# Half batches as the unit of work: four heads by 384 tokens in a slot

## The edit

The unit of work becomes half a batch, 384 tokens. A slot is four heads by 384 tokens, so a unit has two slots and a batch still four; a group (`HG` heads, 768 columns) takes the place of one head in the score steps. The phase product at the end of the first half is kept in `bp` for each quad of heads, and `phase_start` copies it in front of the scan of the second half (the scan has 33 places a head, place 0 being the carry). The state is kept in `ST` and goes on into the second half. Two slots run alone at the start, then 14 run beside the MLP of the unit before (twelve in the loop, two behind it), and one MLP tile stays at the end. `first` is called for each unit and transposes three blocks. The last slot prepares no further slot.

```diff
-NC = S // CH
+UT = 384
+UNITS = S // UT
+NU = UT // CH
+HQ = 4
+QUADS = H // HQ
+SLOTS = UNITS * QUADS
 HP = 2
+HG = HQ // HP
+NC = HG * NU
+J = 12
+NB = UT // J
+NE = NB + 1
+EARLY = QUADS
...
+        def phase_start(eng, link, gate, b, p):
+
+            if not is_early(b, p):
+                eng.wait_ge(u_ready, per_slot(b, p, 1, 1 - QUADS))
+                eng.sem_inc(gate, 1)
+            W = bp[:, quad_of(p)]
+            link(eng.tensor_copy(W[:, :, 0:HQ], W[:, :, P:P + HQ] if unit_of(p) else bp_one[:]))
...
                 elif a[0] == "T":
...
-                    dst = (KT, MT, QT)[i // 3][:, :].rearrange("e (n j) -> e n j", j=J)
-                    src = tr[i % 2][0:E2, :].rearrange("e (j n) -> e n j", j=4)
-                    nc.scalar.copy(dst[:, :, (i % 3) * 4:(i % 3) * 4 + 4], src).then_inc(tr_drained[i % 2], 1)
+                    dst = (KT, MT, QT)[i // 3][:, :].rearrange("e (h n j) -> e h n j", h=HQ, j=J)
+                    src = tr[i % 2][0:E2, :].rearrange("e (j n h) -> e h n j", j=4, h=HQ)
+                    nc.scalar.copy(dst[:, :, :, (i % 3) * 4:(i % 3) * 4 + 4], src).then_inc(tr_drained[i % 2], 1)
...
-            def first(b):
+            def first(b, p):
...
-                for n in range(NC):
+                for n in range(NU):
...
             with pe.Fori(0, B - 1) as b:
-                first(b)
-                for p in range(PAIRS):
-                    slot(b, p, MOE_FILLS[p])
-            first(B - 1)
-            for p in range(PAIRS):
-                slot(B - 1, p, MOE_FILLS[p], False)
+                for p in range(EARLY, EARLY + SLOTS):
+                    slot(b, p, MOE_FILLS[p % QUADS])
+            for p in range(EARLY, SLOTS):
+                slot(B - 1, p, MOE_FILLS[p % QUADS])
+            first(B - 1, SLOTS)
+            for f in range(FILLS):
+                moe_fill(B - 1, TILES - 1, f)
...
+                    for n in range(0 if carry else 1, NU - 1 if carry else NU):
+                        link(b, p, nc.vector.tensor_tensor(ST_tmp[:], ST[:, q, (n - 1) % NU],
+                                                           T[:, :, n:n + 1].to_broadcast([E2, HQ, D]), ALU.mult))
+                        after = ST[:, q, n].rearrange("e (g h) d -> e g h d", g=HP)
+                        link(b, p, nc.vector.tensor_tensor(after, grouped, upd[:, :, :, n, :], ALU.add))
```

More of the change, by code:

```diff
@@ L40 @@
 TOK = 384
-TILES = S // TOK
+TILES = UNITS
 LEVELS = 8
@@ L57 @@
 TR_K, TR_Y = 11, 14
-TR_PAIR = 8
-TR_X = 3
-SC_PAIR = 9
+TR_SLOT = 8
+TR_X = (2, 1)
+SC_SLOT = 9
+EARLY = QUADS
 LAG = 1.15
-N_DVE, N_DVE_PHASE, N_TURN, N_CHAIN = 18, 9, 38, 23
+N_DVE, N_DVE_PHASE, N_TURN, N_CHAIN = (14, 13), 9, 39, 24
 AHEAD = ("a0", "d0", "d1")
@@ L188, in program, with unit_of, quad_of, has @@
         o_sent = [sem(f"o_sent{i}") for i in range(2)]
[L192 to L196, removed]
+        def unit_of(p):
+            return p // QUADS % UNITS
+        def quad_of(p):
+            return p % QUADS
+        def has(b, p, a):
+            norm = isinstance(a, str) and a not in ("end", "U")
+            return not (isinstance(b, int) and norm and p + (a in AHEAD) + 1 >= SLOTS)
+        def is_early(b, p):
+            return isinstance(b, int) and b == 0 and p < EARLY
         def second(b, p):
-            return is_early(b) and p < PAIRS and p % 2 == 1
+            return is_early(b, p) and p == 1
         def un_of(b, p):
@@ L205, in k2_of @@
         def k2_of(b, p):
-            return k2_early if is_early(b) and p < PAIRS else k2
+            return k2_early if is_early(b, p) else k2
         def wait(eng, s, value):
@@ L211, in wait, with ended @@
                 eng.wait_ge(s, value)
+        def ended(b, p, i):
+            return isinstance(b, int) and b == B - 1 and (p, i) > (SLOTS - 1, TR_PRE)
         def tr_value(b, p, i):
@@ L236, in last_y @@
         def last_y(eng, b, p):
[L238 to L243, removed]
+            if isinstance(b, int) and b == 0 and p == 0:
                 return
[L246 to L249, removed]
+            for f in (TR_Y, TR_Y + 1):
+                eng.wait_ge(tr_filled[f % 2], tr_value(b, p - 1, f))
         def level_view(ap, h):
@@ new lines, in normalise, with scan @@
+        def normalise(eng, link, gate, q):
+            W, t = bp[:, q], bp_tmp
+            link(eng.tensor_tensor(t[:, 0:2], W, W, ALU.mult))
+            link(eng.tensor_tensor(t[:, 0], t[:, 0], t[:, 1], ALU.add))
+            eng.sem_inc(gate, 1)
+            link(eng.tensor_scalar(t[:, 0], t[:, 0], -0.5, 1.5, ALU.mult, ALU.add))
+            link(eng.tensor_tensor(W, W, t[:, 0:1].to_broadcast([D, 2, NE * HQ]), ALU.mult))
+        def scan(eng, link, d, q):
+            W, t0, t1 = bp[:, q], bp_tmp[:, 0:2], bp_tmp[:, 2:4]
+            lo, n = d * HQ, (NE - d) * HQ
+            eng.tensor_tensor(t0[:, :, lo:], W[:, :, lo:], W[:, 0:1, 0:n].to_broadcast([D, 2, n]), ALU.mult)
+            link(eng.tensor_tensor(t1[:, :, lo:], W[:, :, lo:], W[:, 1:2, 0:n].to_broadcast([D, 2, n]), ALU.mult))
+            eng.tensor_tensor(W[:, 0, lo:], t0[:, 0, lo:], t1[:, 1, lo:], ALU.subtract)
+            last = eng.tensor_tensor(W[:, 1, lo:], t0[:, 1, lo:], t1[:, 0, lo:], ALU.add)
+            if 2 * d < NE:
@@ L336, in load_kq @@
             def load_kq(b, p):
-                load(b, p, kn[:], k, ld_k, per_pair(b, p, 1, 0))
-                load(b, p, qn[:], q, ld_q, per_pair(b, p, 1, 0))
+                load(b, p, kn[:], k, ld_k, per_slot(b, p, 1, 0))
+                load(b, p, qn[:], q, ld_q, per_slot(b, p, 1, 0))
             def load_v(b, p):
[L341 to L349, removed]
+                src = v.rearrange("b h (u n s) d -> u s (b h) n d", u=UNITS, s=CH)[unit_of(p)]
+                rows = [src[:, bass.ds(b * H + (p // SLOTS * H + quad_of(p) * HQ + h), 1)].rearrange(
+                    "s o n d -> s (o n) d") for h in range(HQ)]
+                if p > 0:
+                    for f in (TR_Y, TR_Y + 1):
+                        sp.wait_ge(tr_filled[f % 2], tr_value(b, p - 1, f))
+                        sp.sem_inc(sp_gate, 1)
+                for h in range(HQ):
+                    dst = vc[:, h // HG, h % HG * NU:(h % HG + 1) * NU, :]
+                    sp.dma_start(dst, rows[h]).then_inc(ld_v, 16)
+            load_a(0, 0)
+            load_kq(0, 0)
+            load_a(0, 1)
+            load_v(0, 0)
             for dst, src in ((wg_sb, wg), (wv_sb, wv), (wo_sb, wo), (w3_sb[0], w1), (w3_sb[1], w2), (w3_sb[2], w3),
@@ L352, in _ @@
                 sp.dma_start(dst[:], src.rearrange("(c x) f -> x c f", x=P)).then_inc(ld_w, 16)
-            for p in range(PAIRS):
-                load_kq(-1, p + 1)
-                if p + 2 <= PAIRS:
-                    load_a(-1, p + 2)
+            for p in range(EARLY):
+                load_kq(0, p + 1)
+                if p + 2 <= EARLY:
+                    load_a(0, p + 2)
                 if p > 0:
-                    load_v(-1, p)
+                    load_v(0, p)
             with sp.Fori(0, B - 1) as b:
-                for p in range(PAIRS):
+                for p in range(EARLY, EARLY + SLOTS):
                     load_a(b, p + 1)
@@ L363, in _ @@
                     load_v(b, p)
-            load_a(B - 1, 1)
+            load_a(B - 1, EARLY + 1)
+            load_kq(B - 1, EARLY + 1)
+            load_v(B - 1, EARLY)
+            load_v(B - 1, EARLY + 1)
         @block.tensor
@@ L377, in moe_fill @@
                         last = nc.tensor.matmul(mo[bank][:, 0:TOK], w[:, c, g * P:(g + 1) * P],
-                                                xT[:, c, x0:x0 + TOK], start=c == 0, stop=c == KM - 1)
+                                                xT[:, c, :], start=c == 0, stop=c == KM - 1)
                 elif f < F_W:
@@ L403, in step @@
                 if a == "bp":
-                    pe.wait_ge(local_ready, per_pair(b, p + 1, 1, 1))
+                    pe.wait_ge(local_ready, per_slot(b, p + 1, 1, 1))
                     wait(pe, tr_drained[TR_BP % 2], tr_value(b, p, TR_BP) - 1)
@@ L485, in step @@
                     f = TR_Y + hd
[L486 removed]
+                    pe.wait_ge(states, per_slot(b, p, 1, 1))
                     wait(pe, tr_drained[f % 2], tr_value(b, p, f) - 1)
                     for n in range(NC):
[L489 removed]
+                        lo = hd * GS + n * CH
                         dst = tr[f % 2][:, n * D:(n + 1) * D]
[L491 to L493 removed]
+                        h, n3 = hd * HG + n // NU, n % NU
+                        state = n3 - 1 if n3 else NU - 1
+                        inter = n3 > 0 or unit_of(p) > 0
+                        last = nc.tensor.matmul(dst, AT[:, hd, n, :], vc[:, hd, n, :], start=True, stop=not inter)
+                        if inter:
+                            last = nc.tensor.matmul(dst, QT[:, lo:lo + CH], ST[:, quad_of(p), state, h, :],
+                                                    start=False, stop=True)
```

(143 more changed lines are left out.)

152 lines of the change are left out of this document (70 added, 82 removed).

## The program it belongs to

```python
for t in range(S):                          # per batch and head, state 48 x 48
    new_re = ar * S_re - ai * S_im          # ar, ai: a[t], magnitude cut to 0.999
    new_im = ar * S_im + ai * S_re
    S_re, S_im = new_re + outer(k[t], v[t]), new_im
    y[t] = q[t] @ S_re
x = y as (tokens, heads * 48)
x = (silu(x @ w_gate) * (x @ w_val)) @ w_out             # 384 -> 1536 -> 384
out = maximum(x @ w1, x @ w2, x @ w3) @ moe2_w_out       # 384 -> 768 -> 384
```

## Baseline

| | before |
|---|---|
| measured, median of 3 | 1839.94 us |
| profiled execution, span | 1839.8 us |
| TensorE matmul busy | 1632.6 us (89%) |
| VectorE busy | 918.2 us (50%) |
| GpSimd busy | 625.1 us (34%) |
| ScalarE busy | 419.0 us (23%) |
| granted TensorE clock, 92 to 322 us | 0.50 to 0.57 |
| granted TensorE clock, 1610 to 1840 us | 1.00 |

### Profiler output for the unedited kernel

One profiled execution on the slowest core, in us unless ns is written; L12 is line 12 of the kernel. 1 busy time (PEld: TensorE's weight loads), 2 busy tenths in 40 slices (PEclk: granted clock), 3 DMA queues, 4 the chain that ended last, 5 costly groups with the idle time before them and its releaser, 6 DMA issues.

```text
span 1839.8 us, 23533 instructions
## 1 busy us (share of the span) xinstructions
PE 1632.6 (89%) x8332; PEld 1158.2 (63%) x8332; DVE 918.2 (50%) x1688; ACT 419.0 (23%) x683; POOL 625.1 (34%) x969
## 2 busy tenths in 40 slices
PE   0678788889899999889989998889989998999999
PEld 0677777766666666666657666666656666655555
DVE  6768687473655526264555526364555527211101
ACT  3230321321314130321314121321314131210100
POOL 1422403081544517181453508172453608100000
PEclk9755555699999999989999999999999999899999
DMA  8010100101010000101000000101000000000000
GB/s 302 26 33 1 32 20 1 33 1 33 1 35 12 26 7 1 48 1 33 1 31 16 22 12 1 47 1 33 1 31 16 7 27 1 26 1 0 13 0 13
DMA packets 43093, 43.57 MB, mean 24 GB/s; under 512 B 26704, under 2 KB 32080, under 8 KB 42960
## 3 DMA queue, kind: packets, MB, share of 16 engines
q1 hardware_dynamic: 39504, 37.17, 6.4%
q10 hardware_dynamic: 3456, 4.72, 0.7%
HBM read 37.16 MB, written 4.72 MB: 23 GB/s over the span
## 4 chain that ended last, share of the span: by engine, by line
PE 38%; issue 27%; POOL 18%; DVE 12%; DMA 2%; ACT 2%; POOLq 1%; SPq 0%; DVEq 0%; ACTq 0%
PE mo L377 10%; PE mo L391 10%; PE sc L459 8%; POOL chain_tmp L281 5%; POOL un L286 4%; POOL un L285 4%; PE mo L384 3%; DMA un<-in_a_im_dram 2%; PE mo L398 2%; POOL q L314 2%; DVE QT L738 1%; DVE AT L760 1%; POOL un L275 1%; DVE KT L737 1%; POOL un L276 1%
## 5 line engine op out<-in xcount | busy, mean ns | idle before, releaser
L459 PEld LDWEIGHTS sc<-QT,KT 96*128 96x128 f32 (+1 forms) x2688 | 360.9, 215 | 108.3 <-issue 44.4
L459 PE MATMUL sc<-QT,KT 96*128 96x64 f32 (+1 forms) x2688 | 371.3, 299 | 37.4 <-DVE KT L732 25.1
L391 PE MATMUL mo<-x2T,w_sb 128*128 128x384 f32 x864 | 311.7, 507 | 1.3 <-ACT x2T L547 1.3
L275 POOL TENSOR_TENSOR un<-un,tmp 128x576 f32<-128x576 f32 x14 | 27.7, 1977 | 654.3 <-DVE tmp L783 654.3
L391 PEld LDWEIGHTS mo<-x2T,w_sb 128*128 128x128 f32 x864 | 161.3, 196 | 96.6 <-issue 9.8
L377 PE MATMUL mo<-xT,wv_sb 128*128 128x384 f32 x576 | 216.9, 515 | 0.0
L377 PE MATMUL mo<-xT,wg_sb 128*128 128x384 f32 x576 | 213.0, 508 | 3.0 <-ACT xT L639 2.4
L384 PE MATMUL mo<-h,wo_sb 128*128 128x384 f32 x576 | 188.5, 487 | 0.0
L760 DVE COPY_PREDICATED AT<-masks,sc 128x384 f32<-128x384 uint32 x192 | 123.0, 641 | 125.6 <-PE sc L459 125.2
L701 DVE TENSOR_TENSOR h<-h,mo 128x384 f32<-128x384 f32 x96 | 52.7, 549 | 206.1 <-PE mo L377 202.2
L384 PEld LDWEIGHTS mo<-h,wo_sb 128*128 128x128 f32 x576 | 108.5, 190 | 73.1
(11 more groups left out here) (123 smaller groups left out, 1922.0 us busy)
## 6 DMA issues: line engine op xcount, KB each, us to landing
kn<-in_k_dram SPq DMA_DIRECT2D x17, 288.0 KB, 4.2
qn<-in_q_dram SPq DMA_DIRECT2D x17, 288.0 KB, 4.5
un<-in_a_re_dram SPq DMA_DIRECT2D x16, 288.0 KB, 2.9
un<-in_a_im_dram SPq DMA_DIRECT2D x16, 288.0 KB, 3.2
vc<-in_v_dram SPq DMA_DIRECT2D x32, 144.0 KB, 2.6
out_dram<-o_sb ACTq DMA_DIRECT2D x24, 192.0 KB, 1.9
w_sb<-in_moe_w_dram SPq DMA_DIRECT2D x3, 1152.0 KB, 15.1
wg_sb<-in_moe_w_gate_dram SPq DMA_DIRECT2D x1, 2304.0 KB, 11.1
```

Source lines behind the costliest of these rows:

```text
L391: last = nc.tensor.matmul(mo[bank][:, 0:TOK], w3_sb[i][:, c, g * P:(g + 1) * P], x2T[:, c, :], start=c == 0, stop=c == KM - 1)
L459: last = nc.tensor.matmul(sc[0:m, hd, n * HALF:(n + 1) * HALF], KT[:, lo:lo + m], rhs, start=True, stop=True)
```

## Measured

The kernel now needs 2.6% less time.

The changed kernel takes 1792.61 us (median of 4 runs, 1792.1 to 1794.94); the kernel before took 1839.45 us (median of 4 runs). The ratio is 0.9744, 95% interval 0.9728 to 0.9761: 46.8 us less.

What follows compares the result with a forecast made beforehand. TensorE, or what it waits for, was taken to set each regime. Fewer lone stretches gave 1839.9 - 63, then + 5 + 8 + 4 - 4 = 1790 us; the prediction named 1788 us, range 1774 to 1803.

Steps and rivals of the forecast that it cites:

- The sum: Whole kernel: 1839.9 - 63 + 5 + 8 + 4 - 4 = 1790 us, with 1788 us named as the likeliest case.
- two lone slots (146.7 us): Start of the kernel: two attention slots of 73.3 us each no longer run alone, 146.7 us taken off.
- one lone tile (120.7 us): End of the kernel: one of the two MLP tiles on TensorE alone goes, 120.7 us taken off.
- two mixed slots with their extras (217 us): Mixed stage: two more slots beside half an MLP tile, about 204 us, plus 5, 8 and 4, minus 4 us.
- in a lone slot TensorE runs at little over half clock and waits for vector work: Attention slots alone at the start: 73.3 us each, TensorE at little over half clock and waiting for vector work.
- the eight short transposes of y: Boundaries: y transposed eight times in three blocks, not four times in six; 8 x 3.4 instead of 4 x 5.6, 5 us more.
- the clock behind the new ones: First matmuls after the four new boundaries: the clock may dip (4.18 us, not 2.10, after the last boundary), 8 us more.
- GpSimd's extra copy: GpSimd's chain ahead of local_ready: one small copy more, 0.3 us in each of 14 slots, 4 us more.
- the last slot: End of the mixed stage: the last slot prepares no successor and loses one TensorE wait for GpSimd, 4 us less.
- The way to a slower kernel: Rival, 14 mixed slots: strided PSUM copies and carried phase delay each by 5.5 us, about 1865 us; slower given 0.04.

## Looking back

### Why the prediction was right

**The main cause.** The change runs two attention slots and one MLP tile fewer alone, and two mixed slots (attention beside half an MLP tile) more. When the last pair of mixed slots was taken apart again, with the half-batch units, the carries and the boundaries kept, the kernel took 1862.98 us instead of 1792.61: the same two slots and the tile need 269.5 us alone and 198.4 us mixed. Of these 71 us some 11 seem to belong to the place: the first of the two slots took 83.2 us alone and waits for GpSimd twice (3.9 and 1.7 us). At the 72.0 us of a lone slot at the start, 60 us are left. Either is more than the whole gain of 46.8 us, so the rest of the change taken together did not make the kernel faster; a lone slot takes 72.0 us after the change and took 73.3 before it.

**The sum.** The prediction took off two lone slots (146.7 us) and one lone tile (120.7 us) and put on two mixed slots with their extras (217 us), and came to 1790 us; it named 1788 and gave no reason for the 2 us. In the traces the lone start is 150.6 us shorter, the end 118.4 us shorter, and the mixed stage 220.0 us longer. Each of these three groups was right within 4 us. Inside the third, two terms were wrong by more, in opposite directions (below); that they cancelled is luck.

**Why a lone slot is dear.** The prediction said that in a lone slot TensorE runs at little over half clock and waits for vector work, and did not part the two. The runs did not part them either. In the lone slots of the kernel before, 25.5 us a slot of dummy matmuls (their result is thrown away) brought the granted clock from 0.55 to 0.9 and cost nothing (1833.64 us against 1841.51). Half as many left the clock at 0.56 to 0.69 and cost 23.6 us. So a lone slot has room for some 25 us of TensorE work, at a clock that this work itself raises; a mixed slot puts MLP matmuls into that room. The ledger has a gain of the same size: 73.3 us of lone slot and 60.4 us of half a tile become 105.7 us, 28 us less for each slot moved. VectorE binds about as tightly as the slow TensorE: in a step with a level of the phase scan its own instructions (two updates of 0.55 us, a copy of 0.57 and some 1.2 us of scan) last as long as the score group of 2.66 us at half clock. How long a lone slot would take at full clock with no work added stays open.

**A term that was too small: the boundaries.** A boundary is the place where y is transposed and the MLP of the next unit begins; there are eight now and were four. The prediction gave the eight short transposes of y 5 us, the clock behind the new ones 8 us and GpSimd's extra copy 4 us, 17 us in all. An ordinary pair of slots grew from 207.8 to 211.4 us, 25 us over seven pairs. At all eight boundaries the first six matmuls in the trace took 4.0 to 4.2 us instead of 2.1 to 2.2; the prediction reckoned with four new ones at this price, and there were seven, since three of the old four had shown none. Seven times 2.1 is 15 us instead of 8. At the old boundaries in the loop the low clock lay in the eighteen transposes (six took 1.51 us, where 0.87 is full rate); with nine, it falls on MLP matmuls too. The copy's 4 us fit: TensorE's wait for GpSimd grew from 4.23 to 4.49 us, 3.4 us over 13 waits, though no run took the copy out.

**A term that was too small on the other side: the last slot.** It prepares no successor, and the prediction took off one wait of 4 us. The last pair was 13.0 us shorter than the others (198.4 against 211.4), 9 us more than that, where the boundaries were 8 us dearer than reckoned. The prediction left out what the wait does to the matmuls behind it: in a loop slot they took 4.05 us instead of 2.10 behind a wait of 4.74. With 4.7 us of dummy matmuls in the place of each wait, and GpSimd about as late as before, the kernel took 1756.29 us, 36.3 us less, or 2.8 us a wait. So some 7 of the 13 us are one wait (4.5 us) and the low clock behind it. The other 6 are open: the last slot also lacks vector work (VectorE is busy 85 us in the last pair, 104 in the others), but no run tested that. With the waits filled the two kinds of pair differ by only 4.3 us, about the one filled wait that the last pair lacks; yet the last pair itself became 2.0 us longer there, its granted clock at 0.96 and that of the others at 0.98 to 0.99, so this difference does not settle it.

**What did not happen.** The way to a slower kernel, mixed slots that each grow by 5.5 us through the four-way copies and the carried phase, would have needed 77 us over 14 slots. The loop's slots grew by 1.8 us each.

### What to carry to other kernels

In a software pipeline, price the slots that run alone at both ends: read one lone slot, one lone piece of the other work and one mixed slot off the timeline, and the difference is what each slot moved inside is worth, here about 28 us. A smaller unit shortens both ends but adds boundaries, and a boundary's price is what its stops and the matmuls behind them cost, not its instructions. A wait of some microseconds in TensorE's stream should be priced with the slow matmuls behind it, here 2.8 us more for a wait of 4.5 us.

### What was not expected of the hardware

Behind each of 13 waits of 4.1 to 5.0 us the matmuls ran for a few us at the lower of TensorE's two clock levels (1.2 and 2.4 GHz; the granted clock was 0.50 in the 4.05 us from 672.77 us on): the first six matmuls in the trace took 3.65 to 4.05 us, and 2.10 us where the wait had been filled. Filling these waits with work whose result is thrown away made the kernel 2% faster (0.9555 against 0.9744 of the kernel before). The page "TensorE: Matmul & The Clock Gate" of the Trainium skill, section "HAM oscillation — how this bites in real kernels", tells of a matmul kernel that waits for a transfer in each step of its loop and runs cold again behind every such wait; the trace agrees, with 4.05 us against 2.10, for a wait on GpSimd.

A TensorE without gaps is not yet a TensorE at full clock. In the lone slots of the kernel before, with one dummy matmul of 384 columns behind each group of score matmuls, it ran without a gap from 225.88 to 268.55 us at a granted clock of 0.50 (0.56 to 0.69 over the slots); with two it was 0.89 to 0.95 over the slots, and the slot with twice the dummies was the shorter one (71.2 against 79.9 us).
